# Attention over 576 queries a head: from ten score units a pair of heads to nine, in groups of two, with one joint unit for the last 64 queries of both heads

### What is the reference?

```python
batch, n_heads, seq, head_dim = (4, 8, 576, 64)      # 16 pairs of heads

def _attn_ref(q, k, v, tau):
    scale = 1.0 / np.sqrt(q.shape[-1])
    scores = scale * np.matmul(q, k.transpose(0, 1, 3, 2))
    thresh = np.max(scores, axis=-1, keepdims=True) - tau
    scores = np.where(scores >= thresh, scores, -1000000000.0)
    scores = scores - np.max(scores, axis=-1, keepdims=True)
    attn = np.exp(scores)
    attn = attn / (np.sum(attn, axis=-1, keepdims=True) + 1e-09)
    return np.matmul(attn, v).astype(np.float32)

def reference(**kwargs):
    ...
    x = _moe_ref(x=x, **moe_kwargs)       # mixing over tokens (rank 32), then a perceptron 512-2048-512
    return _moe2_ref(x=x, **moe2_kwargs)  # causal convolution, sigmoid gate, two 512x512 products
```

### What was edited?

A pair's queries become nine units in place of ten: four full blocks of 128 queries for each head, taken in turn, and one joint unit whose rows 0 to 63 are the last 64 queries of the first head and whose rows 64 to 127 are those of the second. The joint unit's scores are summed in the same banks from twice as many products, with queries padded by 64 columns of zeros. Queries and keys of a pair are laid out anew in SBUF for that, and the host orders them so. Units are taken in groups of two, which run over the ends of pairs: 144 units in 72 groups, where there were 160 in 80 steps. Where a group completes two steps (once in nine groups), both their value products and normalisations lie in one turn of the loop. The normalisation of a joint unit is two instructions of 64 partitions. The thresholds of a group are now two instructions of one column each, with the normalisation between them. The first queries are split in four pieces in place of three, and the order of the last two groups around the token mixing is changed. The diff is cut to its core.

```diff
-Q_START = [0, 128, 256, 384, 448]
-QB = len(Q_START)
+QB = 5
+JOINT = QB - 1
 STEPS = PAIRS * QB
-LAST_TURNS = STEPS - 2
-UNITS = 2 * QB
+UNITS = 2 * KM + 1
+GROUPS = PAIRS * UNITS // 2
+PAIR_QUERIES = 2 * S + TAIL
+PAIR_COLS = PAIR_QUERIES + 4 * HALF
...
+def step_of(n):
+    return n // UNITS * QB + n % UNITS // 2
+def is_joint(n):
+    return n % UNITS == UNITS - 1
+def has_tail(n):
+    return n % UNITS % 2 == 1 or is_joint(n)
+def completed(g):
+    return [step_of(n) for n in (2 * g, 2 * g + 1) if has_tail(n)] if g >= 0 else []
+def completing_group(m):
+    return (m // QB * UNITS + min(m % QB * 2 + 1, UNITS - 1)) // 2
+def completed_through(g):
+    return sum(len(completed(i)) for i in range(g + 1))
+def groups_through(g):
+    return sum(bool(completed(i)) for i in range(g + 1))
...
+    def last_apart(low, pair, a):
+        start = KM * P + a * TAIL
+        if low:
+            return q_lo[:, pair % 3, start:start + P]
+        return in_pair(2 * pair, 2 * HALF + start, 2 * HALF + start + P)
...
     def value_bank(m):
-        return 2 * (2 * m % 3) if m < LAST_TURNS - 1 else O_BANK
+        g = completing_group(m)
+        if m == STEPS - 1:
+            return LAST_BANK
+        if g > GROUPS - 3:
+            return 5
+        return 2 * ((2 * g + 3) % 3) + completed(g).index(m)
+    def value_cols(m):
+        return slice(0, TAIL if m % QB == JOINT else P)
...
     def weigh_values(pe, m):
-        new, pair = new_queries(m), m // QB
+        pair, group, joint = m // QB, completing_group(m), m % QB == JOINT
         if m % QB == 0:
             pe.wait_ge(v_in[pair % 3], 48 * (pair // 3 + 1))
...
+        pe.wait_ge(t_evac, 2 * group + 2)
+        pe.wait_ge(probs_done, min(2 * group + 4, 2 * GROUPS))
+        if group > GROUPS - 3:
+            pe.wait_ge(o_evac, m)
         for kb in range(KM + 1):
             v_block = v_main[:, pair % 3, kb] if kb < KM else v_tail[:, pair % 3]
             for a in range(2):
-                moving = pt[:, m % 3, a * KM + kb if kb < KM else 2 * KM, new]
-                mm = nc.tensor.matmul(psum[D * a:D * a + D, value_bank(m), new], v_block[:, D * a:D * a + D], moving,
-                                      start=(kb == 0), stop=(kb == KM))
+                if joint:
+                    moving = pt[:, m % 3, KM + kb, a * TAIL:a * TAIL + TAIL]
+                else:
+                    moving = pt[:, m % 3, a * KM + kb if kb < KM else 2 * KM]
+                mm = nc.tensor.matmul(psum[D * a:D * a + D, value_bank(m), value_cols(m)], v_block[:, D * a:D * a + D],
+                                      moving, start=(kb == 0), stop=(kb == KM))
         mm.then_inc(o_ready, 1)
...
     def normalise(dve, m):
-        new, q0 = new_queries(m), PAD + Q_START[m % QB]
+        q0, inverses = PAD + m % QB * P, 2 * KM + 1
         dve.wait_ge(o_ready, m + 1)
-        nc.vector.tensor_tensor(x_t[:, m // QB, q0 + new.start:q0 + new.stop], psum[:, value_bank(m), new],
-                                pt[:, m % 3, 2 * KM + 1, new], ALU.mult).then_inc(o_evac, 1)
+        if m % QB == JOINT:
+            for a in range(2):
+                head = slice(D * a, D * a + D)
+                done = nc.vector.tensor_tensor(x_t[head, m // QB, q0:q0 + TAIL], psum[head, value_bank(m), 0:TAIL],
+                                               pt[head, m % 3, inverses, a * TAIL:a * TAIL + TAIL], ALU.mult)
+            done.then_inc(o_evac, 1)
+        else:
+            nc.vector.tensor_tensor(x_t[:, m // QB, q0:q0 + P], psum[:, value_bank(m), 0:P], pt[:, m % 3, inverses],
+                                    ALU.mult).then_inc(o_evac, 1)
...
             until(pe, probs_done, n - 2)
...
+            if n % 2 == 0:
+                until(pe, o_evac, completed_through(n // 2 - 3))
         def score_rows(n):
             await_queries(n)
-            for product in range(3):
+            pair, block, a = n // UNITS, n % UNITS // 2, n % UNITS % 2
+            heads = (0, 1) if is_joint(n) else (a,)
+            for a, product in itertools.product(heads, range(3)):
+                hd = 2 * pair + a
+                if is_joint(n):
+                    queries = last_apart(product == 1, pair, a)
+                else:
+                    queries = block_of(queries_low(hd) if product == 1 else queries_high(hd), hd, block)
+                keys = keys_low(hd) if product == 2 else keys_high(hd)
                 for h in range(2):
-                    mm = score_part(n, product, h)
+                    part = slice(D * h, D * h + D)
+                    mm = nc.tensor.matmul(psum[:, 2 * (n % 3) + h, 0:HALF], queries[part], keys[part],
+                                          start=(a == heads[0] and product == 0), stop=(a == heads[-1] and product == 2))
             mm.then_inc(s_ready, 1)
-        def turn_halves(m, block, keys):
-            for h in range(new_queries(m).start // D, 2):
+        def turn_halves(block, keys):
+            for h in range(2):
                 part = slice(D * h, D * h + D)
-                mm = nc.tensor.transpose(psum[:, T_BANK + h, block * D:block * D + D], keys[part], ident[part, part])
+                mm = nc.tensor.transpose(psum[:, T_BANK + h, block * D:block * D + D], keys[h][part], ident[part, part])
             return mm
...
+        def turn(g, burst):
+            n = 2 * g + burst
+            place = (step_of(n) + 1) % 3
+            pe.wait_ge(probs_done, n + 1)
+            until(pe, t_evac, n)
+            if is_joint(n):
+                starts = [(TAIL + kb * P, 2 * TAIL + kb * P) for kb in range(KM)] + [(S, 0)]
+            elif has_tail(n):
+                starts = [(S + TAIL + kb * P,) * 2 for kb in range(KM)] + [(KM * P,) * 2]
+            else:
+                starts = [(kb * P,) * 2 for kb in range(KM)]
+            for block, at in enumerate(starts):
+                mm = turn_halves(block, [probs[:, place, start:start + P] for start in at])
+            if burst:
+                own = step_of(n)
+                for i, m in enumerate(sorted(completed(g), key=lambda m: m != own)):
+                    pe.wait_ge(inv_spread, completed(g)[-1] + 1)
+                    mm = turn_halves(len(starts) + i, [inv_cols[:, m % 3]] * 2)
             mm.then_inc(t_ready, 1)
...
+        for g in range(GROUPS - 1):
+            if g > 0:
+                turn(g - 1, 1)
+            score_rows(2 * g + 2)
+            score_rows(2 * g + 3)
+            turn(g, 0)
+            for m in completed(g - 1):
+                weigh_values(pe, m)
...
+        def evac(g, burst):
+            n = 2 * g + burst
+            m = step_of(n)
+            act.wait_ge(t_ready, n + 1)
+            first, blocks = (KM, KM + 1) if has_tail(n) else (0, KM)
+            others = []
+            if burst:
+                others = [other for other in completed(g) if other != m]
+                blocks += has_tail(n)
+            def turned(start, count):
+                banks = psum[:, T_BANK:T_BANK + 2, start * D:(start + count) * D]
+                return banks.rearrange("p c (k q) -> p k c q", q=D)
+            for i, other in enumerate(others):
+                nc.scalar.copy(pt[:, other % 3, 2 * KM + 1:2 * KM + 2].rearrange("p k (c q) -> p k c q", c=2),
+                               turned(blocks + i, 1))
+            nc.scalar.copy(pt[:, m % 3, first:first + blocks].rearrange("p k (c q) -> p k c q", c=2), turned(0, blocks)
+                           ).then_inc(t_evac, 1)
...
+            spread_inverses(g - 1)
+            exponent(2 * g + 1)
+            if g > 0:
+                evac(g - 1, 1)
+            else:
                 act.wait_ge(first_q_split[2], 1)
-            if i < LAST_TURNS:
-                evac_first(i)
-        exponent(2 * STEPS - 2)
+                act.wait_ge(first_q_split[3], 1)
+            guard_sums(g)
+            evac(g, 0)
...
-            dve.wait_ge(max_done, last + 1)
-            if first == 0:
+        def threshold(n):
+            dve.wait_ge(max_done, n + 1)
+            if n == 0:
                 dve.wait_ge(tau_ready, 3)
-            nc.vector.tensor_reduce(thresh[:, col_of(first):col_of(last) + 1], bounds[:, col_of(first):col_of(last) + 1],
-                                    AX.X, ALU.add, negate=True).then_inc(thr_done, 1)
+            nc.vector.tensor_reduce(thresh[:, col_of(n):col_of(n) + 1], bounds[:, col_of(n):col_of(n) + 1], AX.X, ALU.add,
+                                    negate=True).then_inc(thr_done, 1)
         def weights(n):
-            m, c = n // 2, n % UNITS
+            m, c = step_of(n), n % UNITS
+            start = TAIL if is_joint(n) else c % 2 * S
             dve.wait_ge(exp_done, n + 1)
-            dve.wait_ge(thr_done, n // 2 + 1)
-            until(dve, t_ready, 2 * m - 4)
+            dve.wait_ge(thr_done, n + 1)
+            if m > 2:
+                dve.wait_ge(t_ready, 2 * completing_group(m - 3) + 2)
             nc.vector.scalar_tensor_tensor(
```

(163 more changed lines are left out.)

176 lines of the change are left out of this document (69 added, 107 removed).

### What does the profiler show before the change?

One profiled execution on the slowest core, in us unless ns is written; L12 is line 12 of the kernel. 1 busy time (PEld: TensorE's weight loads), 2 busy tenths in 40 slices (PEclk: granted clock), 3 DMA queues, 4 the chain that ended last, 5 costly groups with the idle time before them and its releaser, 6 DMA issues.

```text
span 819.1 us, 19267 instructions
## 1 busy us (share of the span) xinstructions
PE 804.6 (98%) x7864; PEld 744.7 (91%) x7864; DVE 448.8 (55%) x1074; ACT 365.2 (45%) x766; POOL 385.0 (47%) x310
## 2 busy tenths in 40 slices
PE   8999999999999899999999999999999999999998
PEld 6887788878888799999999999999999999998987
DVE  6999999999999854423232322313224123366231
ACT  5888888888888742222111221212212112334232
POOL 5999867777681000190460822906509248057000
PEclk9999999999999999999999999999999999999999
DMA  5443342223320022000000000000000102122221
GB/s 151 109 108 94 101 111 78 72 82 104 104 85 15 2 78 78 27 2 30 1 30 2 1 30 1 2 30 1 30 1 2 55 14 94 60 84 97 81 81 64
DMA packets 28774, 44.76 MB, mean 55 GB/s; under 512 B 5456, under 2 KB 15504, under 8 KB 28688
## 3 DMA queue, kind: packets, MB, share of 16 engines
q1 hardware_dynamic: 25648, 38.61, 16.2%
q10 hardware_dynamic: 3040, 4.93, 1.7%
HBM read 34.09 MB, written 8.85 MB: 52 GB/s over the span
## 4 chain that ended last, share of the span: by engine, by line
PE 93%; issue 2%; DVE 2%; ACT 1%; SPq 1%; DMA 0%; POOL 0%; DVEq 0%; ACTq 0%; POOLq 0%
PE psum L368 11%; PE psum L204 10%; PE psum L894 8%; PE psum L893 8%; PE psum L895 8%; PE psum L880 8%; PE psum L878 8%; PE psum L879 8%; PE psum L382 7%; PE psum L1182 2%; PE psum L1184 2%; PE psum L1200 2%; PE psum L1183 2%; PE psum L1199 2%; PE psum L1201 2%
## 5 line engine op out<-in xcount | busy, mean ns | idle before, releaser
L1026 DVE SCALAR_TENSOR_TENSOR h_lo<-psum,h_hi 128x288 fp32r<-128x288 f32 x128 | 58.6, 458 | 244.0 <-ACT h_hi L947 244.0
L947 ACT ACTIVATE h_hi<-psum 128x288 fp32r<-128x288 f32 x128 | 52.7, 412 | 255.5 <-PE psum L880 254.5
L880 PE MATMUL psum<-u_split,w_lo 128*128 128x288 f32 x508 | 150.4, 296 | 0.0
L878 PE MATMUL psum<-u_split,w_hi 128*128 128x288 f32 x508 | 150.2, 296 | 0.0
L879 PE MATMUL psum<-u_split,w_hi 128*128 128x288 f32 x508 | 150.0, 295 | 0.0
L1100 POOL TENSOR_TENSOR conv<-x_t,cw 128x576 f32<-128x576 f32 x14 | 16.1, 1151 | 271.8 <-DVE x_t L1034 271.3
L650 DVE SCALAR_TENSOR_TENSOR probs<-psum,thresh,exp_scores 128x576 f32<-128x576 f32 x160 | 124.1, 812 | 0.8 <-issue 0.3
L495 ACT ACTIVATE exp_scores<-psum,bounds 128x576 f32<-128x576 f32 x160 | 119.9, 750 | 1.6 <-DVE bounds L633 1.6
L633 DVE TENSOR_REDUCE bounds<-psum 128x1 f32<-128x576 f32 x160 | 118.4, 746 | 1.3 <-PE psum L368 1.2
L368 PE MATMUL psum<-qk_split 64*128 64x288 f32 x640 | 105.7, 341 | 2.7 <-DVE probs L650 1.2
L517 ACT COPY probs_t<-psum 128x512 f32<-128x512 f32 (+3 forms) x156 | 100.7, 645 | 10.8 <-PE psum L382 3.9
(11 more groups left out here) (138 smaller groups left out, 1725.1 us busy)
## 6 DMA issues: line engine op xcount, KB each, us to landing
qk_raw<-in_qk SPq DMA_DIRECT2D x60, 216.0 KB, 3.6
out<-o_sb ACTq DMA_DIRECT2D x17, 256.0 KB, 2.0
v_main<-in_v SPq DMA_DIRECT2D x16, 256.0 KB, 2.7
w_stage<-in_w SPq DMA_DIRECT2D x16, 256.0 KB, 3.5
conv<-in_w SPq DMA_DIRECT2D x16, 256.0 KB, 2.5
conv_dram<-conv SPq DMA_DIRECT2D x7, 576.0 KB, 2.8
gates<-conv_dram SPq DMA_DIRECT2D x7, 576.0 KB, 3.7
w_val_stage<-in_w_val SPq DMA_DIRECT2D x4, 256.0 KB, 3.0
```

Source lines behind the costliest of these rows:

```text
L878: nc.tensor.matmul(out, w1_hi[:, cols], u_hi[:, half, d], start=(d == 0), stop=False)
L880: mm = nc.tensor.matmul(out, w1_lo[:, cols], u_hi[:, half, d], start=False, stop=(d == DB - 1))
```

### How long did it take before?

| | before |
|---|---|
| median of 3 runs | 820.36 us (819.38 to 820.36) |
| profiled execution, its own time | 820.92 us |
| profiled execution, span | 819.1 us |
| granted TensorE clock, mean | 0.998 |
| TensorE busy, whole span | 804.6 us (98%) |
| VectorE busy, whole span | 448.8 us (55%) |
| from 135 to 240 us (105 us of attention): TensorE, VectorE, ScalarE, GpSimd busy | 102.98, 102.68, 89.40, 77.06 us |
| from 345 to 819 us (474 us, perceptron and output): TensorE, VectorE busy | 471.44, 150.22 us |

### What was expected?

The attention loop, with TensorE and VectorE tied at 3.40 us a step, was taken as the bound. 27 us for eight steps, less 13 us for joint work, plus 3 us for thresholds, gave 17 us saved: 803 us, range 795 to 811 us.

### Did it help?

The kernel now needs 1.0% less time.

| | before | after |
|---|---|---|
| median | 820.36 us (819.38 to 821.16, 4 runs) | 812.06 us (811.74 to 812.56, 4 runs) |
| ratio to before | | 0.9900 (95%: 0.9883 to 0.9917) |
| profiled execution, its own time and span | 820.92, 819.1 us | 811.74, 809.9 us |
| VectorE's first maximum, and the first of the last two | 7.29 and 275.52 us | 6.61 and 265.99 us |

The change saves 8.3 us between the medians, about half of the 17 us forecast; the two profiled executions lie 9.2 us apart. Between the two maxima of the last line lie 79 steps before (268.2 us) and 71 groups after (259.4 us), so the loop gave 8.8 us of these. The start is 0.7 us earlier, but it varies between executions (6.6 to 7.3 us in the eight traces of this study), and what comes after the loop takes 543.6 us before and 543.9 us after.

A forecast was written before the change was run, and what follows sets the result against it.

The forecast's parts named there:

- the loop sets the pace: Attention loop: TensorE and VectorE tied, one step 3.40 us over TensorE, whose second score unit waits 0.23 us for VectorE's weights.
- The saving from eight steps fewer: Attention loop: eight of 80 steps removed at the old period, 8 x 3.40 = 27 us saved.
- The split thresholds: VectorE, between maximum and normalisation: two threshold instructions gain 0.04 us a group, 3 us in all.
- Ordinary groups: Attention loop: groups keep the old 3.40 us period, less 0.04 us each from the split thresholds.
- The joint work: Attention loop: joint units' added work gives back 1.6 us in each nine groups, eight times over, 13 us.
- The joint unit's score products: TensorE: twelve in place of six, adding about 0.5 us for one joint unit in nine groups, 0.1 us for the other.
- The group with two value products: Once in nine groups: adds about 0.8 us for the value product and 0.2 us for its normalisation.
- The normalisation of a joint unit: VectorE, in the group with two value products: adds 0.2 us.
- the start: Before the attention loop: start and end were to cancel, so no gain or loss.
- The later stages: After the attention loop: unchanged.
- Slower through the lumpy groups: Attention loop: second threshold and joint groups hold up the 3.40 us loop by over 0.25 us in 72 groups, 822 us; slower: 0.03.

### Why was the prediction wrong in size and right in sign?

**The outcome and its cause.** The change runs 144 score units in 72 groups where there were 160 in 80 steps, and saves 8.3 us (820.36 to 812.06 us); 17 us were forecast. The main cause of what is missing is that the joint unit's work and the two-threshold order lie in a loop of dependencies between the engines. Weights on VectorE release TensorE's second score unit, then come transposition and value product, then VectorE's normalisation, and only then the next weights. Nine groups form a cycle, which covers two pairs of heads as ten steps did before; they should have taken nine tenths of the old 33.67 us, 30.3 us. They take 32.8 us: 2.5 us of 3.4 us are given back in every cycle, eight times over. Four runs priced parts of that, each by taking one part away from the changed kernel and reading the steady cycles of its trace: the joint normalisation as two half instructions 0.46 us, the main part of the joint value product 0.37 us, the added score products 0.28 us, and the split thresholds 0.23 us. If these add up, which was not tried, they are 1.34 us of the 2.5 us; the rest has no run of its own.

**That the loop sets the pace** was said in the prediction, and held. After the change VectorE waits for the value product 33 times in 270 us of the trace (10.7 us), and TensorE for the weights 44 times (14.5 us), while both have more idle time than before. A run that moved the second normalisation behind the weights took 0.43 us from one group and put 0.30 us onto the next. It took 812.1 us in all, as the changed kernel does; the 0.12 us a cycle don't show, since the first cycle of its trace had the granted clock at 0.50 for about 7 us in place of 3 us, and was 1.3 us longer.

**The saving from eight steps fewer** was put at 8 x 3.40 = 27 us. The ten steps of a cycle took 33.67 us, not 34.0 us, since two steps a cycle take 3.24 us: they hold the value product and normalisation of the fifth step, with 64 columns. With 34.0 us in the sum the saving came out 0.33 us a cycle too high, 2.7 us in all. An average over a whole cycle was there to be read.

**The split thresholds** were to gain 3 us. This step failed in sign. Put alone into the kernel before, they made it slower, 822.03 us, ratio 1.0017 (1.0008 to 1.0027), and cost 0.25 us in ten steps; put back to one instruction in the changed kernel they gave 0.23 us a cycle. The first threshold now starts right behind the maximum, but where the normalisation behind it waits for the value product, as it does 16 times in the kernel before with the split and once without, nothing is won, and the second threshold, 0.06 us start to start, is placed behind that wait. Ordinary groups of the changed kernel take 3.34 to 3.45 us, 3.41 us in the mean, where 3.36 us were forecast; with one threshold instruction they average 3.41 us too, so there the split neither gains nor costs. Of its 0.23 us a cycle 0.18 us lie in the group with two value products. That the ordinary groups stayed at 3.41 us is 0.45 us a cycle against the forecast, 3.6 us in all.

**The joint work** was put at 1.6 us a cycle, 13 us. Over nine groups of 3.41 us the cycle has 2.1 us, 17 us in all; this term was too small, and it is the one with the largest miss, 4.2 us.
- The joint unit's score products were to cost 0.5 us where the unit is second in its group and 0.1 us where it is first. Leaving the second head's products out took 0.28 us from the first kind of group (3.80 to 3.52 us) and nothing that shows from the other: right in place, a little too large.
- The group with two value products (the double group) was to cost 1.0 us more and costs 1.3 us (4.71 against 3.41 us). Three runs shortened it, each alone: one normalisation instruction in place of two gave 0.47 us, eight of the joint value product's ten matmuls gone 0.38 us, one threshold instruction 0.18 us. The value product's share was put too large, at 0.8 us; the other two too small.
- The normalisation of a joint unit was put at 0.2 us, the price of one over 128 partitions. As two instructions of 64 partitions it holds VectorE 0.68 us from its start to the start of the weights. With one instruction over 128 partitions in its place (which multiplies the second head by the first head's inverses) the double group falls from 4.71 to 4.24 us, and the kernel takes 809.6 us in place of 812.1 us. Of the parts that a run priced, this is the one put too low by most.
- The other group with a joint normalisation was not in the sum. It takes 3.61 us, 0.20 us over an ordinary one. With the single instruction it takes 3.47 us, but the next group is 0.15 us longer, so this price isn't settled.
- The group at the head of a cycle takes 3.66 us, 0.25 us over an ordinary one, and was not in the sum. In its trace the normalisation waits 0.24 us for the value product, ahead of which TensorE has ten transpositions in place of eight, and ScalarE copies inverses twice before the exponent, which holds up the second weights by 0.14 us; no run tested this share.

**How the sum closes:** 17.3 us (the forecast unrounded), less 2.7 us for the steps' average, less 3.6 us for the ordinary groups, less 4.2 us for the joint work and the group at the head, gives 6.8 us, which is eight times 0.85 us. Two more microseconds came from the first two cycles, which were 2.3 us longer than steady ones before and 0.4 us longer after. They fell to the change by no step of the prediction, which put the start at nothing; the granted clock is 0.50 for about 3 us in the first cycle of both traces, and what shortened these cycles was not tested. The later stages are unchanged within 0.3 us, as forecast.

**Slower through the lumpy groups,** the rival named in the prediction: the second threshold and the joint groups were to hold up a loop of 3.40 us by over 0.25 us in each of 72 groups, which was said to give 822 us. That comes out only if the 0.25 us are laid on top of the 803 us, in which the joint groups are charged already. 72 groups of 3.65 us are 263 us, against 272 us for 80 steps of 3.40 us, so the rival's own price gives 811 us; for a slower kernel it takes 0.38 us in each group. The mean group measured is 3.65 us (32.82 us over nine), and the kernel takes 812 us. So the rival's mechanism was the right one and came at nearly its stated size: over nine groups it cost 2.5 us, three quarters of the gain.

**Why two half instructions cost that much.** The trace shows, behind the pair of half normalisations, the threshold starting only when they have ended (144.98 us, the pair's end being 144.95 us) and the weights 0.19 us behind the threshold, in place of 0.06 us. The Trainium skill, page "VectorE: DVE Perf Modes", section "Two Vector instructions with no wait between them", has a model for this: an instruction with an input that starts in another group of 32 partitions than the first input last read from the same memory, or with an output that starts in another group than the last one written to it, is held until every earlier VectorE instruction has finished. By that model the second half, the threshold (SBUF) and the weights (PSUM) are each held. The trace agrees: with one instruction over 128 partitions the threshold starts 0.14 us behind the normalisation, before its 0.22 us are over, and the weights come 0.06 us behind the threshold. That the change of starting partition costs the time, and not the one instruction more, is argued from these starts; no run had two instructions that start on one partition.

### What carries over to other kernels?

Where two engines wait for each other once a turn, price a change by what it puts between the two waits, not by the work it removes: 10% fewer units gave 1% of the time, or about 3% of the loop. An instruction moved out of one wait is free only if it doesn't land behind the next; here a threshold split in two cost 0.25 us in ten steps. Inside such a loop, try to keep VectorE's instructions on one starting partition: the pair of half instructions cost 0.46 us a cycle, more than the six added score products of each joint unit (0.28 us). And compare the granted clock of the executions before reading a microsecond from their medians.

### What did the runs show of the hardware that was not expected?

- Two VectorE instructions of 64 partitions (64x64 each) took 0.68 us to the start of the second instruction behind them; one of 128x64 took 0.20 us.
- Less work on TensorE went with a slower kernel in some turns. With the joint value product shortened, TensorE was busy 1.39 and 1.58 us in two stretches of 2 us, and there the granted clock fell to 0.50 (1.2 GHz) in the second stretch and behind it; in three cycles of the profiled execution the group at that place took 4.87 to 4.96 us in place of 3.42 us. In a later cycle with the same busy times the clock stayed at 1.00 (2.4 GHz). Four executions of the one kernel spread from 809.5 us (mean clock 0.998) to 814.2 us (0.992). No other trace of the eight has such a fall between 20 us and the end of the loop. The Trainium skill, page "TensorE: Matmul & The Clock Gate", section "What's actually happening", says that a hardware monitor sets the array's clock to one of two rates by how busy it has been; the two levels in the rows agree.
